# Routed experts behind top-k attention: scatter, normalising, output stores and two kinds of TensorE work put elsewhere in the schedule

### What is the reference?

```python
# q, k, v: 4 batches, 8 heads, 576 positions, head size 64
scores = q @ k.T / sqrt(64)
kth = 32nd largest score of each row
attn = softmax(where(scores >= kth, scores, -1e9))   # divided by (sum + 1e-9)
x = attn @ v                                         # to 2304 tokens x 512

do = (x @ w_skip) > 0                                # the tokens that go to an expert
e = argmax(x[do] @ w_gate)                           # 8 experts, one for each token
y = softmax(x[do] @ w_gate)[e] * (relu(x[do] @ w1[e]) @ w2[e])   # 512 -> 1024 -> 512
x[do] += y

g = x @ w_gate2                                      # 512 -> 1536
out = (g * sigmoid(g) * (x @ w_val)) @ w_out         # 1536 -> 512
```

### Which lines change?

Five things are moved. All five scatters of a batch are issued in window 4 behind its `mask`, where three were in window 4 and two in window 5. In the first stage GpSimd does the large multiplication of the normalising for three of the four head pairs, one window later than VectorE did, and VectorE keeps the sum and the reciprocal. In SyncE's queue a window's output store comes behind its expert weight loads. TensorE does all the gate and value units of a window behind `turn_probs`, where the first of three stood ahead of it. A `down` part in an expert window is done whole behind `turn_probs`, where half of it stood ahead.

```diff
--- before.py
+++ after.py
@@ -276,6 +276,7 @@
         split_lo = sem("split_lo")
         split_out = [sem(f"split_out{i}") for i in range(2)]
 
+        rden_ready = sem("rden_ready")
         xn_ready = sem("xn_ready")
         xr_T = sem("xr_T")
         xr_Tc = sem("xr_Tc")
@@ -470,10 +471,6 @@
                     sp.wait_ge(scattered, 16 * NT * (m + 1))
                     tokens(m, 0)
                     tokens(m, 1)
-                if m:
-                    for k in downs_at(m - 1, w):
-                        if k % THIRDS == THIRDS - 1:
-                            store(m - 1, k // THIRDS)
                 if m == 0 and w - 1 in WO_AT[:-2]:
                     raw(FC + WO_AT.index(w - 1) + 2)
                 if W_EXP <= w < W_LATE:
@@ -485,6 +482,10 @@
                             expert_w(m, n)
                     if 2 * k + RING + 2 >= 4 * NE and 2 * k + RING < 4 * NE:
                         late_experts(m)
+                if m:
+                    for k in downs_at(m - 1, w):
+                        if k % THIRDS == THIRDS - 1:
+                            store(m - 1, k // THIRDS)
                 if w == W_X:
                     gv(m, 0)
                     gv(m, 1)
@@ -561,6 +562,13 @@
                 pool.wait_ge(q_hi, g + 1)
                 nc.gpsimd.tensor_tensor(rq[:, :], rq[:, :], qs[g % 2][:, :], ALU.subtract).then_inc(q_left, 1)
 
+            def normalise(hp):
+                pool.wait_ge(out_copied, (hp + 1) * VT)
+                pool.wait_ge(rden_ready, hp + 1)
+                hs = slice(2 * hp, 2 * hp + 2)
+                nc.gpsimd.tensor_tensor(xn[:, :, :].rearrange("p t (h d) -> p t h d", h=H)[:, :, hs, :], xu[:, :, hs, 0:D],
+                                        rden[:, :, hs].unsqueeze(3).to_broadcast([P, NT, 2, D]), ALU.mult).then_inc(xn_ready, 1)
+
             def zero_scratch():
                 zeros = a32[:, :, :].rearrange("p f t -> p (f t)")[:, 0:SLOTS // P * DM].rearrange("p (r d) -> p r d", d=DM)
                 nc.gpsimd.memset(zeros, 0.0).then_inc(zero_ok, 1)
@@ -622,9 +630,7 @@
                     for k in splits_at(m - 1, w - 1):
                         alo(m - 1, k)
                 if w == W_PLACE + 1:
-                    scatter(m, range(0, 3))
-                if w == W_PLACE + 2:
-                    scatter(m, range(3, NT))
+                    scatter(m, range(NT))
                 if w == W_LATE + 1:
                     gather(m, range(0, 3))
                 if w == W_LATE + 2:
@@ -653,6 +659,8 @@
                         k_rest(g)
                     if n == 2:
                         zero_scratch()
+                    if c == 0 and 0 <= w - (WIN - 5) < HP - 1:
+                        normalise(w - (WIN - 5))
                     if c:
                         beside(c, w)
             tail()
@@ -981,7 +989,12 @@
                 dve.wait_ge(out_copied, m * WIN + (hp + 1) * VT)
                 hs = slice(2 * hp, 2 * hp + 2)
                 link(nc.vector.tensor_scalar(rden[:, :, hs], xu[:, :, hs, D], 1e-9, None, ALU.add))
+                if m == 0 and hp < HP - 1:
+                    nc.vector.reciprocal(rden[:, :, hs], rden[:, :, hs]).then_inc(rden_ready, 1)
+                    return
                 link(nc.vector.reciprocal(rden[:, :, hs], rden[:, :, hs]))
+                if m == 0:
+                    dve.wait_ge(xn_ready, HP - 1)
                 nc.vector.tensor_tensor(xn[:, :, :].rearrange("p t (h d) -> p t h d", h=H)[:, :, hs, :], xu[:, :, hs, 0:D],
                                         rden[:, :, hs].unsqueeze(3).to_broadcast([P, NT, 2, D]), ALU.mult).then_inc(xn_ready, 1)
 
@@ -1350,11 +1363,10 @@
                 if w == W_ROUTE and part:
                     router_tiles(m)
                 if m:
-                    ks = downs_at(m - 1, w)
-                    for i, k in enumerate(ks):
-                        if len(ks) == 1:
+                    for k in downs_at(m - 1, w):
+                        if not W_EXP <= w < W_LATE:
                             down(m - 1, k, range(part * PF // 2, (part + 1) * PF // 2))
-                        elif i == part:
+                        elif part:
                             down(m - 1, k, range(PF))
                 if W_EXP <= w < W_LATE:
                     j, second = (w - W_EXP) // 2, (w - W_EXP) % 2
@@ -1371,8 +1383,8 @@
                 if w == W_X + 1 and part:
                     for t in range(3, NT):
                         turn_x(m, t)
-                for u in units_at(w):
-                    if (u > units_at(w)[0]) == part:
+                if part:
+                    for u in units_at(w):
                         unit(m, u)
 
             def after(c, w):
```

### What does the profiler show before the change?

The page is one execution under the profiler, slowest core; times in us unless marked ns, Lnnn a source line. Parts: engine busy times, 40 slices in busy tenths (PEclk is TensorE's granted clock), DMA queues, the critical chain, the costliest instruction groups (busy, mean ns, idle before and its releaser), DMA issues.

```text
span 1312.1 us, 32434 instructions
## 1 busy us (share of the span) xinstructions
PE 1163.2 (89%) x13156; PEld 988.5 (75%) x13156; DVE 889.3 (68%) x1851; ACT 565.9 (43%) x1152; POOL 667.5 (51%) x455
## 2 busy tenths in 40 slices
PE   6777777799789997999899997999899998879998
PEld 4445446677679985878689985887789987758997
DVE  8999999977697689877487679866687530003210
ACT  5677765555453344555353244554453221111122
POOL 5977775877672346756473346755672221010023
PEclk9899986799789988999999998999999999999999
DMA  3654327599444352999444343899233368975411
GB/s 120 250 188 145 126 100 279 186 391 389 163 143 148 129 196 91 329 339 341 177 151 155 130 174 111 282 365 323 89 128 129 135 241 299 390 253 176 167 73 33
DMA packets 127199, 263.46 MB, mean 201 GB/s; under 512 B 8823, under 2 KB 25591, under 8 KB 126784
## 3 DMA queue, kind: packets, MB, share of 16 engines
q1 hardware_dynamic: 118240, 245.42, 53.0%
q0 software_dynamic: 3520, 11.52, 2.6%
q10 hardware_dynamic: 5280, 4.33, 1.1%
HBM read 233.33 MB, written 31.07 MB: 202 GB/s over the span
## 4 chain that ended last, share of the span: by engine, by line
PE 59%; issue 14%; DVE 10%; DMA 9%; POOL 5%; ACT 2%; SPq 0%; ACTq 0%; DVEq 0%; POOLq 0%
PE pA L1254 8%; PE pC L1266 7%; DVE wk L946 4%; PE psTU L1191 3%; PE psTU L1175 3%; DMA e<-in_w 3%; PE psS L1166 3%; DVE m L937 2%; PE pC L1317 2%; PE pD L1317 2%; PE pD L1318 2%; PE pC L1318 2%; PE pC L1319 2%; PE pD L1319 2%; PE pA L1317 2%
## 5 line engine op out<-in xcount | busy, mean ns | idle before, releaser
L583 POOL TENSOR_SCALAR sc<-sc,m 128x576 f32<-128x576 f32 x144 | 249.1, 1730 | 244.5 <-DVE m L937 152.9
L937 DVE MAX8 m<-wk 128x8 f32<-128x576 f32 x432 | 310.8, 748 | 0.1
L946 DVE MATCH_REPLACE8 wk<-m,wk 128x576 f32<-128x576 f32 x288 | 214.4, 745 | 0.0
L585 POOL TENSOR_TENSOR ex<-sc,ex 128x576 f32<-128x576 f32 x144 | 205.2, 1425 | 12.0
L937 DVE MAX8 m<-sc 128x8 f32<-128x576 f32 x144 | 108.8, 756 | 81.0 <-ACT sc L666 80.4
L1175 PE MATMUL psTU<-cs,ex 128*128 128x128 f32 x720 | 114.7, 294 | 50.2 <-POOL ex L585 48.5
L615 POOL TENSOR_TENSOR al<-a,ah 128x512 fp32r<-128x512 f32 x48 | 62.7, 1307 | 185.0 <-ACT ah L790 185.0
L1175 PEld LDWEIGHTS psTU<-cs,ex 128*128 128x128 f32 x720 | 92.0, 151 | 81.5 <-POOL ex L585 70.6
L677 ACT ACTIVATE pT<-psTU 128x640 f32<-128x640 f32 x144 | 101.5, 705 | 114.6 <-PE psTU L1175 111.3
L666 ACT ACTIVATE sc<-psS 128x576 f32<-128x576 f32 x144 | 93.8, 651 | 110.5 <-POOL ex L585 77.3
L1191 PEld LDWEIGHTS psTU<-vb,pT 128*64 128x64 f32 x2560 | 95.1, 148 | 55.3 <-ACT pT L677 30.0
(11 more groups left out here) (167 smaller groups left out, 2551.4 us busy)
## 6 DMA issues: line engine op xcount, KB each, us to landing
e<-in_w SPq DMA_DIRECT2D x120, 1024.0 KB, 9.0
wh<-wh_scratch SPq DMA_DIRECT2D x48, 512.0 KB, 3.7
wl<-wl_scratch SPq DMA_DIRECT2D x48, 512.0 KB, 4.6
more<-in_w SPq DMA_DIRECT2D x12, 1024.0 KB, 14.7
rq<-in_qx SPq DMA_DIRECT2D x32, 320.0 KB, 4.4
rk<-in_kx SPq DMA_DIRECT2D x32, 288.0 KB, 4.2
wh_scratch<-wh SPq DMA_DIRECT2D x12, 512.0 KB, 2.7
wl_scratch<-wl SPq DMA_DIRECT2D x12, 512.0 KB, 4.2
```

Source lines behind the costliest of these rows:

```text
L583: nc.gpsimd.tensor_scalar(sc[n % SB][:, :], sc[n % SB][:, :], m8[n % SB][:, TOPK - 1:TOPK], None, ALU.is_ge).then_inc(mask_ready, 1)
L585: nc.gpsimd.tensor_tensor(ex[n % 2][:, 0:S], sc[n % SB][:, :], ex[n % 2][:, 0:S], ALU.mult).then_inc(probs_ready, 1)
L937: nc.vector.max(m8[n % SB][:, 8 * r:8 * r + 8], (wk[n % 2] if r else sc[n % SB])[:, :]).then_inc(done, 1)
L946: nc.vector.match_replace(out=wk[n % 2][:, :], in_to_replace=m8[n % SB][:, 8 * r:8 * r + 8], in_values=(wk[n % 2] if r else sc[n % SB])[:, ...
```

### How fast was the old version?

| | |
|---|---|
| median of 3 runs | 1315.45 us (1311.9 to 1317.69) |
| profiled execution | 1313.89 us, span 1312.1 us |
| TensorE matmul busy | 1163.2 us, 89% |
| VectorE busy | 889.3 us, 68% |
| GpSimd busy | 667.5 us, 51% |
| ScalarE busy | 565.9 us, 43% |
| chain that ended last | PE 59%, issue 14%, DVE 10%, DMA 9%, POOL 5%, ACT 2% |
| first stage, 0 to 193 us | PE 141.54, DVE 186.43, POOL 143.68 us busy |
| gate windows of stage 1, 383 to 480 us | PE 94.57, DVE 70.98, POOL 35.38 us busy |
| windows 0 to 5 of stage 2, 480 to 520 us | PE 31.99, DVE 36.51, POOL 27.93 us busy |
| expert windows of stage 2, 520 to 632 us | PE 108.08, DVE 88.29, POOL 70.03 us busy |

### What happened to the run time?

Run time stayed within half a per cent, down by 0.34%.

The change made the kernel 0.34% faster: 1309.95 us median of 22 runs (1302.99 to 1314.81), against 1314.4 us for the kernel before (22 runs, 1308.18 to 1319.58), ratio 0.9966, 95% interval 0.9951 to 0.9981. The prediction was 1318 us and slightly slower. Single executions of one kernel lie far apart (35 of the kernel before: 1302.84 to 1319.85 us), by more than any part of the change is worth. Single traces are compared only over short stretches.

The account below looks back on a forecast made before the run. The prediction summed places where an engine waits, with VectorE setting the first stage's pace: -2.5 + 3 + 3.8 = +4.3 us, about 1319 us, leaned to 1318 us. Range 1308 to 1326 us.

Parts of the forecast that it names:

- the scatter, forecast at 3 us more: Windows 4 to 6 of three stages: the wait is moved, not removed, about 1 us more in each stage.
- three links: Scatter: TensorE's 4.00 us token wait goes; window 5's mask comes 2.6 us later; window 6's mask comes as much later.
- The multiplications, forecast at 2.5 us less: First stage: three multiplications of 0.83 to 1.08 us leave VectorE for GpSimd without delaying a mask, 2.5 us less.
- The units, forecast at 3.8 us more: Gate windows: 3.3 us more in stage 1's first, 0.5 us together in stages 2 and 3.
- the first wait: First gate window of stage 1: the unit behind the turning leaves its earlier time empty, 3.3 us more.
- full either way: Later gate windows: TensorE has no free time with either order of the units, so no change there.
- The down parts and stores, forecast at nothing: Expert windows: TensorE is bound there and hardly waits, so moving these changes nothing.
- its strongest way to the other side: VectorE's slack absorbs the late mask, scatter gives 4 us in each of three stages, first gate window recovers: about 1304 us.

### Why was the prediction wrong?

The main cause of the gain is that the five scatters are issued in one window, together with the normalising multiplications that left VectorE in the first stage; the gate and value units behind the turning of the probabilities give half of it or more back. Alone, the one scatter measured 0.9972 (0.9947 to 0.9997) of the kernel before, the multiplications 0.9978 (0.9951 to 1.0005), the units 1.0039 (1.0011 to 1.0066), the down parts with the stores 1.0004 (0.9977 to 1.0031). The whole measured 0.9966 (0.9951 to 0.9981), the whole without the one scatter 0.9987 (0.9971 to 1.0004), the whole without the move of the units 0.9924 (0.9896 to 0.9952). The four parts multiply to 0.9993, which with intervals of 0.25% each is compatible with 0.9966 and doesn't prove it.

**The step that failed: the scatter, forecast at 3 us more.** Measured, it gives 3.7 us by the ratio (1314.1 times 0.0028; 0.4 to 7.0 us by the interval). The prediction had three links. The tokens come earlier and TensorE's 4 us wait for them goes: right, the matmul that turns them has no wait any more. The mask of window 5 is 2.6 us later, behind two more issues: right, TensorE's wait for it rose from 2.72 to 5.28 us in stage 2 of the kernel after. That lateness is passed on through the score copy and VectorE to the mask of window 6: wrong. The score copy that waits for the mask of window 5 fills the same one of four buffers again, with the scores of window 9, and so has no bearing on the mask of window 6. In stage 2 of the kernel before it was done at 514.01 us and VectorE read it at 523.35, 9.3 us later; after the change it was done at 514.06 and read at 519.34, still 5.3 us later. (The `max` that starts at 513.70 in the kernel before, just behind the copy, reads the scores of window 7.) In GpSimd's own queue the two issues only change places with the mask of window 5, so the same work as before stands ahead of the mask of window 6. That mask ends 16.5 us after the slot numbers began, before 17.5. It came 1 us sooner: GpSimd had been idle for 1.09 us ahead of it, waiting for the 32nd largest score, and VectorE now has that score sooner, as its small operations for the expert table take 1.5 us there instead of 3.0. A delay enters a chain only where the next link has no slack, and here it had 5 to 9 us.

**Why the scatter then gains.** With two scatters the tokens hang on the mask of window 5: slot numbers, three scatters, 32nd largest score, mask, two scatters, landing, load, turning. The kernel that did 1.6 us of VectorE work ahead of that score, with two scatters, showed it: the mask started 1.6 us later, and the first expert matmul came 1.4 to 1.8 us later in each stage. With one scatter the tokens no longer wait for that mask. TensorE's two waits, for the mask of window 5 and for the tokens, were 2.71 + 3.16, 2.72 + 4.00 and 3.59 + 3.62 us in stages 1 to 3 of the kernel before; after the change only the first is left, 4.90, 5.28 and 5.68 us, so 3.9 us less in all. The stretch from slot numbers to first expert matmul was 18.05 to 18.24, 20.50 to 20.69 and 20.74 to 21.17 us in all five kernels with the old scatter and the old small operations, and 16.85 to 17.19, 19.45 to 19.63 and 18.30 to 18.78 us in the three with the one scatter alone or in the whole. The sum of the differences, about 5 us, is a little over the 3.7 us of the ratio and inside its interval. A rival, that the gain is VectorE's small operations being no longer slowed beside the masking, is not supported: with one scatter and these operations put back beside the mask (2.3 us together, against 3.0 in the kernel before and 1.5 in the kernel after) the stretches stayed short and the kernel measured 0.9937. That kernel brought back only half of the slowing, so a small share of it stays possible, and why its total is so low is not known.

**The multiplications, forecast at 2.5 us less: right by the trace.** VectorE sets the pace of the first stage (busy 186.4 of 193 us), and the trace with that part alone is 2.8 us ahead at the start of stage 1; the four kernels with this part are 2.0 to 2.9 us ahead. The ratio gives 2.9 us, with an interval that reaches zero.

**The units, forecast at 3.8 us more: right in sign and in the first wait, with two terms missing.** Alone they cost 5.1 us by the ratio (0.39%; 1.4 to 8.7 us by the interval), and 0.4% inside the whole. In the first gate window of stage 1 TensorE waits 4.3 us instead of 1.1 us, 3.2 us as forecast. Not forecast was the clock: behind that wait the next 3.9 us of matmuls ran at a granted clock of 0.50 to 0.51, the 1.2 GHz level, with a 288-column matmul at 0.44 us instead of 0.29; with the first unit ahead of the turning the clock stayed at 1.00 there. From the trace, 12 matmuls (the gate half of the first unit) took 2.9 us instead of 1.6, so 1.3 us on top. The Trainium skill, "TensorE: Matmul & The Clock Gate", Part 1, has the same two levels and says that TensorE falls to the lower one after idling; the trace agrees. The other missing term has the opposite sign. The prediction held TensorE to be full either way in the later gate windows, but with the first unit ahead it waited there twice 0.57 us for VectorE to use a bank, in each of stages 1 and 2, and with the units behind the turning two windows of each of these stages take 11.6 us instead of 12.6. With both terms the gate windows of stages 1, 2 and 3 changed by +3.2, -2.3 and +0.3 us where the units alone were moved, and by +2.4, -0.4 and +0.4 us after the whole change. That is 1.2 to 2.3 us more in all, at the low end of what the ratio allows; where the rest of the ratio's 5.1 us would lie stays open.

**The down parts and stores, forecast at nothing: right**, 1.0004, with an interval of 0.27% to either side. The expert windows of stage 2 that looked 2.3 us shorter after the change were 1.2 to 2.3 us shorter in each of the three single parts that leave the order there as it was.

With the scatter at its measured size the prediction's own sum would have been -2.5 - 3.7 + 3.8 = -2.4 us, against 4.5 us less measured. The measured 1309.95 us lies inside the stated range of 1308 to 1326 us, which is the width of the range and no merit of the mechanism. Two sums of the prediction are also a little off without bearing on this: +4.3 us on 1315.45 us is 1319.75 us, not 1319; and its strongest way to the other side, 12 us from the scatter and 2.5 us from the multiplications with the gate window recovered, comes to about 1301 us, not 1304.

### What carries over to other kernels?

When a part is put in front of another on an in-order engine, follow the delay through each link to the instruction that really reads the buffer: with a ring of four score buffers, the copy that waited for the mask of window 5 held the scores of window 9, and 2.6 us more of waiting cost nothing, because even then it was read 5.3 us after it was done. A chain of transfers (scatter, load, use) that is interleaved with another chain's steps inherits that chain's waits; issue it in one piece, if the other chain has slack to pay for it. Work placed ahead of a wait can be worth more there than its own length: it fills the wait, and here it also kept TensorE at full clock. But look at the later windows too, where the same order made TensorE wait for a bank: here the filler unit was worth 0.4% by the ratios, and 1.2 to 2.3 us by the traces of the gate windows.

### What did the runs show of the hardware?

TensorE's granted clock fell to 0.50 to 0.51 behind its wait of 4.3 us in the first gate window, and was 0.50 from 519 to 523 us of the kernel before, around the end of its wait of 4.00 us for the tokens; behind the wait of 1.13 us it stayed at 1.00.

Small VectorE operations change their length with what GpSimd does beside them. The scalar operation on 128x5 that writes `r_s` took 1.17 us in the kernel before, where it began 0.26 us after GpSimd's masking multiplication and ended within 0.03 us of it (513.30 and 513.27 us). Beside GpSimd's comparison it took 0.38 us, and beside the issue of an indirect transfer 0.17 to 0.20 us in stages 1 and 2 after the change and 0.77 us in stage 3. The large multiplication `xn<-xu,rden` on VectorE took 1.87 to 1.89 us (median) in the seven kernels with the first unit ahead of the turning, and 0.83 us in the three with it behind, where the masks fell at other times. In the last window of stage 1 before the change it began at 476.42 us and took 1.86, and GpSimd's masking multiplication ran from 476.19 to 477.60: it looks as if VectorE waited for that and then took about its usual time. The Trainium skill, "SBUF — State Buffer", section "SBUF: two separate sides", describes a port pair shared by VectorE and GpSimd; against a GpSimd operation that reads SBUF, a VectorE operation with two SBUF inputs is one of those that need it, and whichever starts first holds it for its whole instruction. The multiplication has two such inputs, and its end, 0.68 us behind that of GpSimd's, agrees roughly. What this cost the kernel was not tested.
